# Counting 31 thresholds for four tiles of tokens in one matrix product, and summing four blocks afterwards

## The diff under test

In the 31-way passes the flags of a tile take 32 columns and not 64, so that four tiles of tokens fill the 128 columns of one product, against the 32 columns of those tiles' expert choices. Only the four diagonal blocks (32 rows by 8 columns) mean anything; VectorE takes three of them off the room left, one after another, and compares the last. There are 6 products in place of 12 in such a pass, and 3 linked subtractions in place of 1. The 63-way passes stay as they were. A round is 49 units in place of 48: the vote of pass 3 and all behind it come one unit later.

```diff
-ROUND_AT, ROUND = 11, 48
-COUNT_AT, VOTE_AT = [0, 5, 12, 19, 24, 30], [2, 8, 15, 21, 26, 32]
-LIST_AT, RANK_AT, OWNED_AT = 33, 36, 40
+ROUND_AT, ROUND = 11, 49
+COUNT_AT, VOTE_AT = [0, 5, 12, 19, 25, 31], [2, 8, 15, 22, 27, 33]
+LIST_AT, RANK_AT, OWNED_AT = 34, 37, 41
...
+        def packed(k_):
+            return 4 if BITS[k_] <= 5 else 2
...
             def count(r, k_):
-                for t in range(0, TILES, 2):
+                n_ = packed(k_)
+                for t in range(0, TILES, n_):
                     if t % (TILES // 2) == 0:
                         pe.wait_ge(over_ready, 2 * (r * PASSES + k_) + 1 + 2 * t // TILES)
-                    last = pe.matmul(count_ps, over16[:, t:t + 2, :].rearrange("p t w -> p (t w)"),
-                                     chosen16[:, t:t + 2, :].rearrange("p t e -> p (t e)"),
-                                     start=(t == 0), stop=(t == TILES - 2))
+                    last = pe.matmul(count_ps[:, 0:n_ * EXPERTS], over16[:, t * (P // n_):(t + n_) * (P // n_)],
+                                     chosen16[:, t:t + n_, :].rearrange("p t e -> p (t e)"),
+                                     start=(t == 0), stop=(t == TILES - n_))
...
             def over(k_, keys, least=None):
-                n_ = WAYS[k_]
+                n_, wide = WAYS[k_], P // packed(k_)
+                outs = over16[:, 0:TILES * wide].rearrange("p (t w) -> p t w", w=wide)
...
             def counted(r, k_):
                 dve.wait_ge(count_done, r * PASSES + k_ + 1)
-                w, odd = WAYS[k_], slice(SPAN, SPAN + WAYS[k_])
-                link(dve.tensor_tensor(short[0:w, :], left[odd, :], count_ps[odd, EXPERTS:2 * EXPERTS], ALU.subtract))
+                w, n_ = WAYS[k_], packed(k_)
+                missing = left
+                for a in range(1, n_):
+                    at, to = P // n_ * a, P // n_ * ((a + 1) % n_)
+                    link(dve.tensor_tensor(short[to:to + w, :], missing[at:at + w, :],
+                                           count_ps[at:at + w, a * EXPERTS:(a + 1) * EXPERTS], ALU.subtract))
+                    missing = short
                 dve.tensor_tensor(full16[0:w, :], count_ps[0:w, 0:EXPERTS], short[0:w, :], ALU.is_ge).then_inc(full_ready, 1)
```

More of the change, by code:

```diff
@@ L215, in program @@
         alive, picked = put("alive", [P, EXPERTS]), put("picked", [P, 1])
-        short, full16 = put("short", [SPAN, EXPERTS]), put("full16", [P, EXPERTS], BF16)
+        short, full16 = put("short", [P, EXPERTS]), put("full16", [P, EXPERTS], BF16)
         room, left, owned = put("room", [P, EXPERTS]), put("left", [P, EXPERTS]), put("owned", [P, EXPERTS])
@@ L228, in program @@
         here = put("here", [P, TILES, P], BF16)
-        over16 = put("over16", [P, TILES, SPAN], BF16)
+        over16 = put("over16", [P, TILES * SPAN], BF16)
         put = region(C + 64 * KB, 12 * KB)
@@ L255, in program @@
         w_og_part, w_og_ps, bias_ps = bank[3], bank[4][:, 0:4 * EXPERTS], bank[0][:, 320:320 + EXPERTS]
-        count_ps, owned_ps = bank[4][:, 0:2 * EXPERTS], bank[5][:, 0:TILES * EXPERTS]
+        count_ps, owned_ps = bank[4][:, 0:P // 32 * EXPERTS], bank[5][:, 0:TILES * EXPERTS]
         list_ps = bank[4][:, 300:300 + 2 * CT]
@@ L1344, in _ @@
             dve.wait_ge(quad_done, QUADS * N_BLK)
-            dve.memset(over16[:, :, :], 0.0)
+            dve.memset(over16[:, :], 0.0)
             dve.memset(full16[:, :], 0.0)
@@ L1363, in over @@
                     if least is None:
-                        dve.tensor_tensor(over16[:, ts, 0:n_], values, ways, ALU.is_ge).then_inc(over_ready, 1)
+                        dve.tensor_tensor(outs[:, ts, 0:n_], values, ways, ALU.is_ge).then_inc(over_ready, 1)
                     else:
-                        dve.scalar_tensor_tensor(over16[:, ts, 0:n_], values, least[:, 0:1], ways,
+                        dve.scalar_tensor_tensor(outs[:, ts, 0:n_], values, least[:, 0:1], ways,
                                                  ALU.subtract, ALU.is_ge).then_inc(over_ready, 1)
```

## What the kernel has to compute

```python
x = _moe_ref(x, ...)                       # g = s * relu(x @ w_in)**2 + b;  x2 = g @ w_out
logits = x @ w_gate                        # 3072 x 8
order = np.argsort(-logits.flatten())
for idx in order:                          # the kernel does this in 7 rounds, one expert closed in each
    tok, e = (int(idx) // E, int(idx) % E)
    if assigned[tok] >= 0 or counts[e] >= cap:
        continue
    assigned[tok] = e
    counts[e] += 1
for e in range(E):
    h = np.maximum(x[assigned == e] @ w1[e], 0.0)
    out[assigned == e] = h @ w2[e]
```

## The kernel as it stood

| | |
|---|---|
| time, median of 3 runs | 958.78 us (957.18 to 959.91) |
| time of the profiled execution | 958.45 us, its span 956.4 us |
| TensorE matmul busy | 942.6 us, 99% of the span |
| VectorE busy | 506.8 us, 53% |
| chain that ended last | TensorE 94% of the span |
| of it, the down product (line 1136) | 27% |
| of it, the routing counts (line 1062) | 1% |
| granted TensorE clock | 0.998 |

### Its profile

The page is one execution under the profiler, slowest core; times in us unless marked ns, Lnnn a source line. Parts: engine busy times, 40 slices in busy tenths (PEclk is TensorE's granted clock), DMA queues, the critical chain, the costliest instruction groups (busy, mean ns, idle before and its releaser), DMA issues.

```text
span 956.4 us, 18613 instructions
## 1 busy us (share of the span) xinstructions
PE 942.6 (99%) x7532; PEld 760.9 (80%) x7532; DVE 506.8 (53%) x1116; ACT 295.1 (31%) x552; POOL 238.1 (25%) x224
## 2 busy tenths in 40 slices
PE   8999999999999999999999999999999999999997
PEld 5776777777787777777777777777898998998996
DVE  4754655665655465467666667770444244434420
ACT  2443444344443453010101010100443443534521
POOL 5532212221322000001111111001335534643611
PEclk9999999999999999999999999999999999999999
DMA  9985566566665568767575767285626446545500
GB/s 317 331 323 200 214 234 248 216 222 231 233 232 189 195 237 289 258 182 236 195 235 172 238 197 232 89 237 171 212 100 208 162 133 199 174 129 182 176 34 34
DMA packets 81413, 193.54 MB, mean 202 GB/s; under 512 B 8880, under 2 KB 17456, under 8 KB 81328
## 3 DMA queue, kind: packets, MB, share of 16 engines
q1 hardware_dynamic: 77488, 179.76, 55.6%
q0 software_dynamic: 3840, 12.59, 4.0%
HBM read 129.14 MB, written 63.18 MB: 201 GB/s over the span
## 4 chain that ended last, share of the span: by engine, by line
PE 94%; SPq 1%; DMA 1%; DVE 1%; issue 1%; ACT 0%; POOLq 0%; POOL 0%; DVEq 0%
PE bank L1033 28%; PE bank L1136 27%; PE bank L1177 14%; PE bank L1192 14%; PE bank L984 2%; PE bank L1062 1%; PE bank L895 1%; PE bank L854 1%; PE bank L1157 1%; PE bank L883 1%; DMA staging<-in_w_in 1%; PE bank L919 1%; SPq L429 1%; PE bank L997 1%; PE bank L1087 1%
## 5 line engine op out<-in xcount | busy, mean ns | idle before, releaser
L1033 PE MATMUL bank<-x,wi_hi 128*128 128x512 f32 x768 | 242.4, 397 | 1.5 <-DVE x L1250 1.5
L1033 PEld LDWEIGHTS bank<-x,wi_hi 128*128 128x128 f32 x768 | 141.0, 188 | 52.8 <-issue 16.3
L691 POOL TENSOR_TENSOR w_lo<-w_raw,w_hi 128x512 fp32r<-128x512 f32 x72 | 93.3, 1304 | 299.6 <-ACT w_hi L800 299.3
L1256 DVE SCALAR_TENSOR_TENSOR u_sb<-u_sb,cst 128x512 f32<-128x512 f32 x96 | 79.4, 827 | 145.0 <-ACT u_sb L733 144.8
L1033 PE MATMUL bank<-x,wi_lo 128*128 128x512 f32 x384 | 149.8, 390 | 0.0
L1136 PE MATMUL bank<-wo_b,g_back 128*128 128x512 f32 x552 | 137.9, 400 | 0.0
L800 ACT ACTIVATE w_hi<-w_raw 128x512 fp32r<-128x512 f32 x128 | 76.5, 636 | 167.7 <-DMA w_raw<-in_w 167.3
L733 ACT ACTIVATE u_sb<-bank 128x512 f32<-128x512 f32 x96 | 57.4, 598 | 194.5 <-PE bank L1033 194.5
L1136 PEld LDWEIGHTS bank<-wo_b,g_back 128*128 128x128 f32 x552 | 99.4, 189 | 18.8 <-issue 0.8
L1532 DVE TENSOR_TENSOR w_lo<-w_raw,w_hi 128x512 fp32r<-128x512 f32 x56 | 60.7, 1084 | 68.5 <-ACT w_hi L800 67.7
L1177 PE MATMUL bank<-xg_hi,w_hi 128*128 128x384 f32 x256 | 86.9, 339 | 0.0
(11 more groups left out here) (195 smaller groups left out, 1213.2 us busy)
## 6 DMA issues: line engine op xcount, KB each, us to landing
g_rows<-g_sb SPq DMA_DIRECT2D x96, 512.0 KB, 3.0
g_back<-g_rows SPq DMA_DIRECT2D x80, 512.0 KB, 4.0
w_raw<-in_w SPq DMA_DIRECT2D x128, 256.0 KB, 4.1
x_rows<-x SPq DMA_DIRECT2D x25, 256.0 KB, 4.8
g_back<-g_rows SPq DMA_DIRECT2D x16, 384.0 KB, 4.5
kT<-in_k_turned SPq DMA_DIRECT2D x22, 256.0 KB, 4.1
qT<-in_q_turned SPq DMA_DIRECT2D x22, 256.0 KB, 3.9
vin<-in_v SPq DMA_DIRECT2D x22, 256.0 KB, 4.2
```

The lines of the kernel that those rows point to most:

```text
L691: pool.tensor_tensor(low, w_raw[:, (p * E_PIECES + n) % RAW, :], high.bitcast(F32), ALU.subtract).then_inc(w1_lo_done, 1)
L1033: last = pe.matmul(up[i % 2][:, :], w[:, t, fs], x[:, half, t, :], start=(t == 0 and n_ == 0), stop=(t == DT - 1 and n_ == 2))
L1256: dve.scalar_tensor_tensor(u, u, sc_s, u, ALU.mult, ALU.mult).then_inc(u_done, 1)
```

## Measured

Change in run time: -0.53%.

| | before | after |
|---|---|---|
| time, median of 6 runs each | 958.64 us | 954.04 us (952.39 to 955.80) |
| ratio to before, 95% interval | | 0.9947 (0.9935 to 0.9958) |
| time of the profiled execution | 958.45 us | 955.80 us, its span 953.5 us |
| first count to the product on the last tile's list (`late_hot`) | 290.6 us | 286.0 us |

The change makes the kernel 4.6 us faster. The last row is from the traces, 380.53 to 671.11 us before and 382.11 to 668.15 us after: the stretch in which routing runs. It is 4.5 us shorter, so the gain lies there.

A forecast was written before the change was run, and what follows sets the result against it. The prediction took TensorE to set the pace while the x2 rows are computed. Saved products, -4.2 us, and waits in pass 4, +3.0 us, sum to -1.2 us, 957.6 us; it predicted 957.5 us, range 954.7 to 959.9.

The forecast's parts named there:

- The saved products: In 28 31-way counts on TensorE, 12 products become 6 at 25 ns each: 0.15 us a count, 4.2 us removed.
- The waits in pass 4: Before pass 4's vote, VectorE 0.4 us later, TensorE 0.15 us earlier: 0.5 us idle in six rounds, 3.0 us back.
- The larger round: Routing schedule: same 384 units spread otherwise; last list seven units later, still ahead of unit 368, no wait at stage end.
- the case that pass 4 hides its wait: No idle time before pass 4's vote: 954.6 us; faster by over 0.3% was given 0.32.
- Its way to slower: Wider count products cost 45 ns: 1.0 us saved, 3.0 us or more of waits, about 961 us; slower given 0.09.

## Afterwards

### Why the prediction was wrong

**The main cause of the outcome.** TensorE sets the pace while the x2 rows are computed, and each 31-way count fell from 0.30 to 0.16 us of it, with 0.02 us less behind it: 28 counts, 4.5 us. The measured time fell by 4.6 us, from 958.64 to 954.04. With the six wide products issued twice, all else left as changed, the kernel took 958.97 us beside 959.11 before: the number of products is the gain. With the new schedule and three subtractions but the twelve old products it took 957.99 us; from there to the changed kernel is 0.44% by the ratios, 4.2 us. So the schedule may have given some tenths of the 4.6 us, and the products gave the rest.

**The saved products: right.** The prediction had 25 ns a product with 16 or with 32 moving columns and 4.2 us in all; the chain shows 26 ns with 32 and 25 with 16. The 0.14 us of a count make 3.9 us, and the 0.02 us less behind each, which the prediction did not have, another 0.6. The Trainium skill, page "TensorE: Matmul & The Clock Gate", section "Back-to-back issue gap", gives, for a product taken by itself, one floor of about 25 ns for up to 64 moving columns. The trace agrees at 16 and 32 columns; with 96 columns, in packed lists by four tiles, a product took 45 ns.

**The waits in pass 4: the step that failed.** The prediction said that pass 4 has no room before its vote in any of the six rounds that prepare a list, so that the two added subtractions there (0.4 us), with TensorE 0.15 us earlier, give back 0.5 us a round, 3.0 us in all. What they gave back is nothing that can be seen: with the old twelve products, the new schedule and the two linked operations added, the kernel took 957.99 us beside 958.05 with the schedule alone. After the change the flags of pass 4 still end 0.53 us before the vote. They need to end only about 0.06 us before it, so 0.47 us of room is left.

**Why it was read wrongly.** First, a distance of 0.26 us between the flags and the vote's weight load was read as no room. TensorE shows a gap of 0.26 us before such a load even where the flags ended 0.9 us earlier. Where a load really waits, it starts 0.05 to 0.06 us after the flags and the gap is longer (0.89 us at 508.33 us of the kernel before). So the row that was read had 0.20 us of room. With the packing in rounds of 48 units, where this pass was disturbed again, its vote lost 0.16 us, not 0.5.

Second, the size came from one round, and that round was disturbed. Its first `where` took 1.29 us where the same line takes 0.27 us two rounds later, because GpSimd's subtraction, 472.02 to 473.31 us, ran beside it. In the undisturbed round the flags end 0.94 us before the vote. There VectorE waits for the count, so its chain moves with TensorE's 0.15 us, and the distance falls only by the 0.4 us of the subtractions, to 0.53 us. Moved away by one step of the weights' table, GpSimd's operation left this `where` at 0.27 us and made `here`, in pass 3, 2.86 us long and not 1.76. The group's mean in the trace before, 307 ns over 24, would have told: its median is 265 ns, and 23 of these with one of 1,290 ns give a mean of 308. The Trainium skill, page "SBUF — State Buffer", section "Who interferes with whom", says that VectorE and GpSimd share a pair of ports, held for a whole instruction. It names `tensor_scalar` and operations with two inputs in SBUF as those that can wait for it. The trace agrees: the 1.29 us `where` is a `tensor_scalar`, and `here` has two inputs in SBUF.

**The larger round: nearly right.** It was said to spread the same 384 units otherwise and not to matter. Alone it gave 0.12% (0.03 to 0.21). With the packing it is needed: in rounds of 48 units the changed kernel took 955.36 us, since pass 3's vote then waits for the longer chain (0.13 or 0.14 us idle in four rounds, 0.57 and 0.86 us in two where GpSimd interferes).

**The other branches.** The prediction named 954.6 us for the case that pass 4 hides its wait, and that is what happened; it was held for the less likely one. Its way to slower, products of 45 ns, rested on no row (and 28 x 0.03 us is 0.8, not 1.0 us saved); it did not occur at this width. That pass 4's room exists but is finite is shown by four more linked operations in it: 956.19 us, with 0.3 us idle per undisturbed round where 0.8 us were added.

### What to carry to other kernels

Before one row's distance is multiplied by a number of rounds, look at the same row in two or three other rounds, and at the group's mean beside the row's own duration: an operation several times as long as its group is disturbed, and says nothing of the others. Where TensorE is the bound and small products stand between large ones, the number of products is what counts, so packing several into one product pays while the moving columns stay few (16 to 32 here) and the engine that sums the blocks ends before its next deadline. Here the loss was larger than the gain once that room was used up: with the token lists packed by two tiles as well the kernel took 951.22 us, and by four tiles 954.47 us. And before a distance is called no room, look at a row that really waits: here a gap of 0.26 us before a weight load meant nothing, and only what exceeded it was lost.

### What the runs showed of the hardware that was not expected

An operation of 24 elements a partition on VectorE can take 1.3 us if it meets one of GpSimd's that takes 1.29 us: `where` 1.29 us (normally 0.27), and in the kernel after `key` 1.36 us (normally 0.24), which made a vote in the second round wait (a gap of 0.69 us, 0.43 us more than usual). That `key` began at 430.85 us and GpSimd at 430.88, so a start a few hundredths of a us ahead in the trace does not tell who goes first. `here`, normally 1.76 us, took 2.82 to 2.86 us where GpSimd began first. Where `here` began first (540.43 us, with the packing in rounds of 48 units) it kept its 1.76 us, and GpSimd's operation, begun at 540.54, took 2.79 us. The six products with 96 moving columns took 45 ns each, so a packing that halves the products and quadruples the columns saved 0.03 us of 0.30.
